# Returning the inverted blocks on another queue, an unbroken inversion, and a later split of the second weight matrix

## What was changed

Four things. The return of the blocks from `td_dram` moves from ScalarE's list to SyncE's, between the two stores and the loads from `wd_dram`. The steps 5 to 14 of `invert`, which `x_low` stood in the middle of, become one group ahead of it. VectorE's `join_y1` moves ahead of the third slice's `leaky` and the second's `low`. And `w_out` is split in eight parts of 2 instead of six of 3 and less, from the seventh part (6) on during the first piece, behind `u_in(0)` on ScalarE; those parts are loaded by GpSimd's queue, the odd parts of `w_out` are staged in `x2` instead of `uT`, and the wait for all parts moves from `join_y2(0)` to the first `raw`.

```diff
--- before.py
+++ after.py
@@ -109,16 +109,20 @@
 
         x2T = {m: uT[:].rearrange("p i t -> p (i t)")[:, 0:6 * P].rearrange("p (j t) -> p j t", j=3) for m in range(NCH - 1)}
 
-        FO = 3
+
+        FO, LATE = 2, 6
         parts = [("in", j, 1024 * h) for j in range(2) for h in range(2)] + [("rest", 0, 0)]
         parts += [("out", f, min(FO, NF - f)) for f in range(0, NF, FO)]
-        stages = (hraw[:].rearrange("p k h t -> p (k h t)"), uT[:].rearrange("p i t -> p (i t)"))
-        landed = [sum(32 if kind == "rest" else 16 for kind, _, _ in parts[c % 2:c + 1:2]) for c in range(len(parts))]
+        stages = (hraw[:].rearrange("p k h t -> p (k h t)"), uT[:].rearrange("p i t -> p (i t)"),
+                  x2[:].rearrange("p s n -> p (s n)"))
+        landed = [sum(32 if kind == "rest" else 16 for kind, _, _ in parts[(c % 2) + (LATE if c >= LATE else 0):c + 1:2])
+                  for c in range(len(parts))]
+        in_part = lambda c: w_part[c % 2 + (2 if c >= LATE else 0)]
 
         def staged(c):
 
             kind, i, n = parts[c]
-            stage = stages[c % 2]
+            stage = stages[0 if c % 2 == 0 else 1 if kind == "in" else 2]
             if kind == "in":
                 return stage, lambda x: win[x][:, i, n:n + 1024]
             if kind == "rest":
@@ -154,7 +158,7 @@
         l_stored, a_loaded, w_stored, w_loaded = sem("l_stored"), sem("a_loaded"), sem("w_stored"), sem("w_loaded")
         init, zeroed, padded = sem("init"), sem("zeroed"), sem("padded")
         pads, ti_loaded, t_stored = sem("pads"), sem("ti_loaded"), sem("t_stored")
-        w_part = [sem("w_part_even"), sem("w_part_odd")]
+        w_part = [sem("w_part_even"), sem("w_part_odd"), sem("w_part_even_late"), sem("w_part_odd_late")]
         gate_in, w_high, w_low = sem("gate_in"), sem("w_high"), sem("w_low")
         h_raw, h_leaky, h_high = sem("h_raw"), sem("h_leaky"), sem("h_high")
         x_made, x_high, x_ready = sem("x_made"), sem("x_high"), sem("x_ready")
@@ -254,8 +258,24 @@
                                           wgate[0:kn, j, :], start=(j == 0), stop=(j == 2))
             mm.then_inc(lg_made, 1)
 
+        def load_part(eng, c):
+            kind, i, n = parts[c]
+            raw_, _ = staged(c)
+            if c >= 2:
+                eng.wait_ge(w_low, c - 1)
+            if kind == "in":
+                eng.dma_start(raw_, w_in[i * P:i * P + P, n:n + 1024]).then_inc(in_part(c), 16)
+            elif kind == "rest":
+                for h in range(2):
+                    eng.dma_start(raw_[halves[h]].rearrange("k (g c) -> k g c", c=P),
+                                  w_in[2 * P:DM, :].rearrange("k (g h c) -> h k g c", h=2, c=P)[h]).then_inc(in_part(c), 16)
+            else:
+                eng.dma_start(raw_, w_out.rearrange("(f p) n -> p f n", p=P)[:, i:i + n]).then_inc(in_part(c), 16)
+
         def raw(act, m, i):
             act.wait_ge(h_made, NS * m + i + 1)
+            if NS * m + i == 0:
+                act.wait_ge(w_low, len(parts))
             if NS * m + i >= 2:
                 act.wait_ge(hT_out, NS * m + i - 1)
             nc.scalar.copy(hraw[:, i % 2], ps[:, HH:HH + 2, 0:2 * P]).then_inc(h_raw, 1)
@@ -336,9 +356,16 @@
                              la[:].rearrange("p s t -> p (s t)")).then_inc(t_stored, 16)
                 sp.dma_start(wd_dram.rearrange("j y q s t -> (j y q) (s t)"),
                              lw[:].rearrange("p s t -> p (s t)")).then_inc(w_stored, 16)
-                sp.wait_ge(w_stored, 16 * p + 16)
+                sp.wait_ge(t_stored, 16 * p + 16)
                 if p:
                     sp.wait_ge(ut_made, p)
+                for j in (0, 2, 1):
+                    for ty in range(2):
+                        q0 = HP * ty + SUB * j
+                        at = SUB * (j // 2)
+                        to = t32[q0:q0 + SUB, :, SUB:2 * SUB] if j == 1 else ti[q0:q0 + SUB, :, at:at + SUB]
+                        sp.dma_start(to, td_dram[j, ty].rearrange("q s t -> s q t")).then_inc(ti_loaded, 16)
+                sp.wait_ge(w_stored, 16 * p + 16)
                 for j in (1, 3, 0, 2):
                     to = (xf, wi)[j % 2]
                     for si in range(2):
@@ -416,16 +443,21 @@
                 pool.wait_ge(w_high, c + 1)
                 nc.gpsimd.tensor_tensor(place(1), raw_, place(0).bitcast(F32), ALU.subtract).then_inc(w_low, 1)
 
-            for c in range(8):
+            for c in range(5):
                 part_low(c)
+            load_part(pool, 6)
             pool.wait_ge(t1_made, 4)
             load_w(2)
-            for c in range(8, len(parts)):
-                part_low(c)
+            part_low(5)
+            load_part(pool, 7)
             pool.wait_ge(t3_made, 2)
             pool.wait_ge(w_loaded, NLOAD * 16)
             pool.wait_ge(ti_loaded, NTURNED * 16)
             load_b(1)
+            for c in range(6, len(parts)):
+                part_low(c)
+                if c + 2 < len(parts):
+                    load_part(pool, c + 2)
 
             for n in range(NCH - 1):
                 p = n + 1
@@ -799,21 +831,10 @@
                     act.wait_ge(x_made, p)
                 nc.scalar.copy(gn, ps[:, S0:S0 + 2, :].rearrange("p o (q t) -> p o q t", t=C)[:, :, :, 0:D]).then_inc(gn_out, 1)
 
-            def from_blocks(p):
-                act.wait_ge(t_stored, 16 * p + 16)
-                for j in (0, 2, 1):
-                    for ty in range(2):
-                        q0 = HP * ty + SUB * j
-                        at = SUB * (j // 2)
-                        to = t32[q0:q0 + SUB, :, SUB:2 * SUB] if j == 1 else ti[q0:q0 + SUB, :, at:at + SUB]
-                        act.dma_start(to, td_dram[j, ty].rearrange("q s t -> s q t")).then_inc(ti_loaded, 16)
-
             def join_y2(p):
                 act.wait_ge(y2_made, p + 1)
                 if p:
                     act.wait_ge(p_made, 2 * p)
-                else:
-                    act.wait_ge(w_low, len(parts))
                 nc.scalar.copy(y2.rearrange("p (y m) t -> p y m t", y=2),
                                ps[:, S0:S0 + 2, 0:256].rearrange("p y (m t) -> p y m t", m=8)).then_inc(y2_out, 1)
 
@@ -844,23 +865,9 @@
                 act.wait_ge(s_made, n + 1)
                 nc.scalar.copy(sn[:], cols(S1, HP)[:, :, 0:D]).then_inc(sn_out, 1)
 
-            def load_part(c):
-                kind, i, n = parts[c]
-                raw_, _ = staged(c)
-                if c >= 2:
-                    act.wait_ge(w_low, c - 1)
-                if kind == "in":
-                    act.dma_start(raw_, w_in[i * P:i * P + P, n:n + 1024]).then_inc(w_part[c % 2], 16)
-                elif kind == "rest":
-                    for h in range(2):
-                        act.dma_start(raw_[halves[h]].rearrange("k (g c) -> k g c", c=P),
-                                      w_in[2 * P:DM, :].rearrange("k (g h c) -> h k g c", h=2, c=P)[h]).then_inc(w_part[c % 2], 16)
-                else:
-                    act.dma_start(raw_, w_out.rearrange("(f p) n -> p f n", p=P)[:, i:i + n]).then_inc(w_part[c % 2], 16)
-
             def part_high(c):
                 raw_, place = staged(c)
-                act.wait_ge(w_part[c % 2], landed[c])
+                act.wait_ge(in_part(c), landed[c])
                 nc.scalar.copy(place(0), raw_).then_inc(w_high, 1)
 
             def load_gate():
@@ -869,20 +876,19 @@
 
             def two_parts(c):
                 part_high(c)
-                if c + 2 < len(parts):
-                    load_part(c + 2)
-                if c + 1 < len(parts):
-                    part_high(c + 1)
-                    if c + 3 < len(parts):
-                        load_part(c + 3)
+                if c < 4:
+                    load_part(act, c + 2)
+                part_high(c + 1)
+                if c < 4:
+                    load_part(act, c + 3)
 
             def x_in(m):
                 act.wait_ge(x_made, m + 1)
                 nc.scalar.copy(xT[0][:].rearrange("p j t -> p (j t)"), two(HH)[:, 0:6 * P]).then_inc(x_high, 1)
 
             wa_in(0)
-            load_part(0)
-            load_part(1)
+            load_part(act, 0)
+            load_part(act, 1)
             load_gate()
             two_parts(0)
             two_parts(2)
@@ -890,18 +896,19 @@
             act.wait_ge(init, NINIT)
             bks_in(0)
             gn_in(0)
+            r_in(0)
             two_parts(4)
-            r_in(0)
-            two_parts(6)
-            from_blocks(0)
-            two_parts(8)
-            part_high(10)
             join_y2(0)
             join_x64(0)
             for n in range(NCH):
                 p, m = n + 1, n - 1
                 more, dense = p < NCH, n > 0
                 u_in(n)
+                if n == 0:
+                    two_parts(6)
+                    two_parts(8)
+                    two_parts(10)
+                    part_high(12)
                 if dense:
                     raw(act, m, 7)
```

(6 more changed lines are left out.)

## The program it belongs to

```python
# recurrence over 768 steps, 32 (batch, head) pairs, state 40 x 40
for t in range(S):
    y[t]  = r[t] @ state
    Sa    = state @ a[t]
    state = state * w[t] - outer(Sa, b[t]) + outer(v[t], k[t])
# dense layer on the 3072 rows of y (320 wide), then eight experts, one per row
h = x @ w_in                      # 320 -> 2048
x = max(0.01 * h, h) @ w_out      # 2048 -> 320
e = argmax(x @ w_gate)            # of 8
out = gate * (max(x @ w1[e], 0) @ w2[e])
```

## The kernel as it stood

| | |
|---|---|
| time, median of 3 runs | 1311.64 us (1311.41 to 1319.06) |
| the profiled execution: time, span | 1319.58 us, 1317.8 us |
| TensorE busy | 1155.6 us, 88% |
| VectorE, ScalarE, GpSimd busy | 52%, 29%, 17% |
| mean granted TensorE clock | 0.91 |
| TensorE busy between 205 and 880 us (repeated pieces) | 624.97 of 675 us, mean clock 0.93 |
| TensorE busy between 60 and 130 us (first piece) | 48.78 of 70 us, mean clock 0.65 |
| one part of `w_out`, 960 columns: ScalarE, GpSimd | 0.99 us, 2.20 us |

### Profiler output for the unedited kernel

The page is one execution under the profiler, slowest core; times in us unless marked ns, Lnnn a source line. Parts: engine busy times, 40 slices in busy tenths (PEclk is TensorE's granted clock), DMA queues, the critical chain, the costliest instruction groups (busy, mean ns, idle before and its releaser), DMA issues. The chain is left out here.

```text
span 1317.8 us, 43879 instructions
## 1 busy us (share of the span) xinstructions
PE 1155.6 (88%) x19697; PEld 918.2 (70%) x19697; DVE 687.2 (52%) x1124; ACT 381.1 (29%) x596; POOL 223.2 (17%) x235
## 2 busy tenths in 40 slices
PE   3368898989899898989999898989955999999996
PEld 3267797978789787878889797879853444444443
DVE  5536565646656565656656565643334444444441
ACT  1312232232323232232313223232210433433331
POOL 7421111110111111020111110000001123222321
PEclk8657898989999898989989898999975999999998
DMA  8442323130222323031232312020667001100110
GB/s 144 100 62 42 46 41 57 32 62 10 53 43 52 46 41 57 11 68 24 51 45 41 57 33 45 7 51 3 238 179 264 20 27 34 36 31 31 35 30 5
DMA packets 107471, 74.19 MB, mean 56 GB/s; under 512 B 76558, under 2 KB 97041, under 8 KB 107282
## 3 DMA queue, kind: packets, MB, share of 16 engines
q0 software_dynamic: 11136, 32.13, 13.7%
q1 hardware_dynamic: 72418, 32.79, 9.8%
q10 hardware_dynamic: 23728, 6.44, 2.5%
HBM read 58.73 MB, written 13.24 MB: 55 GB/s over the span
## 5 line engine op out<-in xcount | busy, mean ns | idle before, releaser
L293 DVE SCALAR_TENSOR_TENSOR hraw<-hraw 128x512 f32<-128x512 f32 x96 | 65.8, 685 | 173.9 <-ACT hraw L261 173.9
L261 ACT COPY hraw<-cps 128x512 f32<-128x512 f32 x96 | 56.2, 585 | 323.0 <-PE cps L221 323.0
L234 PE MATMUL cps<-wout_high,hT_high 128*128 128x320 f32 x384 | 136.1, 355 | 0.1
L1762 PE MATMUL ey_ps<-w,ehT 128*64 x448 | 126.9, 437 | 2.1 <-DVE ew2b L1847 2.1
L217 PE MATMUL cps<-xT_high,win_high 128*128 128x256 f32 x384 | 120.1, 313 | 9.4 <-ACT hraw L261 8.8
L1764 PE MATMUL ey_ps<-ew2b,ehT 128*64 128x320 f32 x448 | 126.9, 437 | 0.0
L234 PE MATMUL cps<-wout_low,hT_high 128*128 128x320 f32 x384 | 125.6, 327 | 0.0
L234 PE MATMUL cps<-wout_high,hT_low 128*128 128x320 f32 x384 | 125.4, 327 | 0.0
L217 PE MATMUL cps<-xT_high,win_low 128*128 128x256 f32 x384 | 110.4, 287 | 0.0
L217 PE MATMUL cps<-xT_low,win_high 128*128 128x256 f32 x384 | 110.2, 287 | 0.0
L1762 PEld LDWEIGHTS ey_ps<-w,ehT 128*64 128x64 f32 x448 | 61.9, 138 | 68.0 <-issue 19.7
(11 more groups left out here) (231 smaller groups left out, 2481.6 us busy)
## 6 DMA issues: line engine op xcount, KB each, us to landing
w<-in_moe_w SPq DMA_DIRECT2D x8, 1280.0 KB, 14.1
w<-in_moe_w SPq DMA_DIRECT2D x8, 1024.0 KB, 11.8
wa<-in_w POOLq DMA_DIRECT2D x12, 320.0 KB, 6.9
wa<-in_a POOLq DMA_DIRECT2D x12, 320.0 KB, 8.1
bk<-in_b POOLq DMA_DIRECT2D x24, 160.0 KB, 4.5
bk<-in_k POOLq DMA_DIRECT2D x24, 160.0 KB, 4.9
rv<-in_r POOLq DMA_DIRECT2D x24, 160.0 KB, 4.6
rv<-in_v POOLq DMA_DIRECT2D x24, 160.0 KB, 4.9
```

The source lines that it names most:

```text
L234: mm = nc.tensor.matmul(ps[:, OO + s, 0:DM], hT[y][:, i % 2, h, s * P:s * P + P], wout[x][:, 2 * i + h, :], start=(i == 0 and h == 0 and ( ...
L261: nc.scalar.copy(hraw[:, i % 2], ps[:, HH:HH + 2, 0:2 * P]).then_inc(h_raw, 1)
L293: nc.vector.scalar_tensor_tensor(out=hraw[:, i % 2], in0=h, scalar=SLOPE, in1=h, op0=ALU.mult, op1=ALU.max).then_inc(h_leaky, 1)
L1762: nc.tensor.matmul(y_ps[halves[0], s % 2, 0:DM], hT[:, half, f, 0:HT], wt["w2"][:, bass.ds(e, 1), half * 4 + f, :], start=first, stop=last)
```

## A guess before measuring

TensorE was taken to set the pace, busy 93% in the repeated pieces. From 1312 us, 11 x 6.9 = 76 us and 8 us for the first piece came off: 1228, rounded to 1230 us, 8 times in 10 between 1208 and 1262.

## Measured

Faster: a run takes 6.6% less time than it did.

The changed kernel takes 1227.56 us (median of 4 runs, 1224.95 to 1232.61) against 1313.25 us of the kernel before (4 runs): a ratio of 0.9345, 95% interval 0.9302 to 0.9388. The profiled execution took 1224.95 us with a span of 1223.2 us. Between the two profiled executions the gain is 94.6 us, more than the 85.7 us between the medians, since the profiled execution of the kernel before (1319.58 us) was slower than the four timed ones. The figures by piece come from the two profiles and may be too large by as much.

What follows compares the result with a forecast made beforehand.

Steps and rivals of the forecast that it cites:

- main mechanism forecast for the repeated pieces: First join of the inverse: return issued by SyncE about 1.7 us behind the store, so TensorE's wait goes in 11 pieces.
- The wait costs twice: TensorE at the first join: idle time of 4.4 us, then a slow clock costing 4 us, in each piece.
- the idle time: TensorE's wait for the returning blocks before the first join: 4.4 us saved in each of 11 pieces.
- the clock's share: Stretch behind the first join, granted clock 0.50 for some 9.6 us: 4 us saved in each piece.
- new waits on VectorE: Repeated pieces: waits on VectorE that the slow clock had covered, 1.5 us taken off the gain of each piece.
- The unbroken inversion: Repeated pieces: inversion ends about 4 us earlier, helping the blocks land near 425, ahead of TensorE at 431.6.
- The first piece: First join could start near 59 instead of 74.22, but ScalarE's weight splitting limits the gain to 8 us.
- seven late parts of the weights: First piece, ScalarE ahead of its copy of the state: from 83 on about 7.5 us a pair, ending near 107.
- The strongest other way: Clock falls regardless, second join waits as long as the first did, split delays first piece 6 us: 1318 us; no separate chance.

## Review

### Why the prediction was right, term by term

Forecast were 1230 us, between 1208 and 1262; measured were 1227.6 us, 0.9345 of the time before (0.9302 to 0.9388). The main mechanism forecast for the repeated pieces is the one found. That the number came within 3 us is in part luck: the sizes of three terms were off, with opposite signs.

**The main cause.** The solved blocks come back through DRAM to the first join of the inverse. ScalarE issued that return 9.6 us behind the store, since it stood behind the third copy of the dense layer in its list, and TensorE, which sets the pace, sat idle for 4.4 us in each of 11 pieces and then ran at half its clock. On SyncE's queue the return is issued 1.75 us behind the store and the wait is gone. With this move alone the kernel took 1248.8 us, 64.9 of the 86 us less. With all the rest of the change kept and the return put back on ScalarE it took 1303.8 us.

**The wait costs twice: right.** The forecast counted the idle time and the slow clock behind it as two terms. In the profile a piece went from 74.7 to 67.0 us, 4.2 us of it idle time and 3.5 us busy time on the same matmuls. With the wait left in place but filled by 34 matmuls whose result is not used, the granted clock behind it was 1.00 where it had been 0.50, in all 11 pieces, and the time 1288.9 us, 24.8 us less with more work. So idle time ahead of the stretch lowers the clock, and nothing in the stretch does. 0.50 and 1.00 are the two levels, 1.2 and 2.4 GHz. The Trainium skill, in "TensorE: Matmul & The Clock Gate", section "HAM oscillation — how this bites in real kernels", tells of a kernel in which a wait for DMA returns with every tile and the clock drops each time. The traces here agree, with 0.50 behind each wait of 4.2 to 4.6 us in the kernel before and 1.00 in its place once the wait is filled or gone.

**Mis-sized: the clock's share.** It was put at 4 us a piece: half of a stretch of 9.6 us in the fifth piece, and a little off for the others. For that piece 4 is about right. From the start of the first join to the start of the third it took 10.06 us, and the same work took 5.83 us in the changed kernel, 4.2 less. But that piece is one of five in which the clock stayed low that long. In the other six the stretch took 8.0 to 8.5 us. Both kinds are in the timeline of TensorE in the kernel before:

```profile
211.48 1.93 PE L532 MATMUL cps<-ti,lt 64*64 64x32 f32 x64 [4.56 <-DMA t<-td_dram]
219.90 2.08 PE L551 MATMUL cps<-wi,y 64*64 64x32 f32 x64
436.33 1.93 PE L532 MATMUL cps<-ti,lt 64*64 64x32 f32 x64 [4.32 <-DMA t<-td_dram]
446.39 2.08 PE L551 MATMUL cps<-wi,y 64*64 64x32 f32 x64
```

The mean loss in this stretch is 3.3 us, and 2.4 us in the profile of the kernel with the return put back, where only one of 11 pieces took 10 us. So the clock's share differs from one profiled execution to the next with the same wait ahead of it, and one piece is too few to size it. Over a whole piece the profile gave 3.5 us, and filling the wait gave back 2.3 (medians) to 3.1 (profiles).

**Mis-sized, and for another reason than thought: new waits on VectorE.** 1.5 us a piece were taken off for them. In the full change there are none (no wait of TensorE in the repeated pieces is above 0.7 us but for one of 1.5 us that no releaser explains), because the change also puts `y1`, which the second join needs, ahead of two instructions of the dense layer on VectorE. With only the return moved they were there: 1.1 us at the second join in each piece, a period of 69.1 instead of 67.0 us. Moving `y1` as well brought the time to 1234.8 us, 14.0 us less. The forecast has no term for this part of the diff; it is the second cause.

The terms of a repeated piece add up so: 0.5 us too much for the clock, 0.2 us too much for the idle time and 1.5 us too much taken off leave 7.7 us in the profile against 6.9 forecast. The profiled execution of the kernel before took 6 us more than the median, so that the whole gain is 94.6 us between the profiles and 85.7 between the medians. The forecast of 84 us was too small beside the profiles and hits the medians. One small reading was off too: TensorE was put as free for the first join at 431.6 us, and its wait there began at 432.0, which changes no term.

**The unbroken inversion: less than thought.** It was named as one reason why the blocks would be there in time. With the return and the join moved and the weights split as before, the kernel took 1234.8 us without it and 1234.5 us with it. Without it the eight loads of the other half of the blocks (from `wd_dram`) came late for the second join in 3 of 9 pieces, by 1.1 us at most. With only the return moved, it brought 6.8 us (1248.8 to 1242.0). 3.9 of the 6.6 us that the profiles show for ten pieces are busy time on the same matmuls, at a mean clock that was below 1.00 in five pieces and then in one. What holds the clock up there stays open.

**The first piece: its steps missed, its sum held.** This was luck. The first join was put near 59 us and started at 55.2. The forecast passed over the second join in this piece. It waited 7.7 us, to 64.8, for the eight loads from `wd_dram`, which SyncE issues behind the return: with the return put back on ScalarE and the same loads of weights beside them, they were issued 1.9 us sooner and the second join started at 59.1. The seven late parts of the weights were put from 83 us on at 7.5 us a pair. The first was rounded at 86.6, and a pair took 6.1 us. Thus the copy of the state behind them came at 105.5, where about 107 was forecast, 9.0 us sooner than before against 8 forecast.

Nor does the gain need the full set of changes. The first copy of the dense layer, which ends this piece, came at 125.06 us before and at 115.70 with the full change. It came at 117.75 with the weights split as before and all else changed, and at 113.47 with the weights split as before and only the return and the join moved. It came at 113.68 with the return put back on ScalarE and the rest of the change kept. There the later split leaves fewer parts of the weights ahead of the return in ScalarE's list, which issues it at 51.6 us instead of 64.3. So moving the return and splitting the weights later both bring this gain, by an earlier return, and they don't add up. What the later split adds to the moved return, at most the 7 us between 1234.5 and 1227.6, was not settled, as the runs of the two kernels overlap.

**The strongest other way.** It had the clock fall in this stretch whatever the wait, the second join wait for the loads queued on SyncE as long as the first had, and the split hold up the first piece by 6 us, for 1318 us. The clock stayed at 1.00. The second join waited for those loads in the first piece alone, and the first piece became shorter.

### What to carry to other kernels

A load that only waits for a store belongs in the list of an engine that stands at that store, not behind compute of another stage that happens to sit ahead of it. Here the return came 1.75 us behind its store in SyncE's list and 9.6 us in ScalarE's. Whether an earlier place in ScalarE's own list would have done as well was not run. Look also at what the moved load now stands ahead of: in the first piece the second join waited 7.7 us for the eight loads issued behind it.

Count a wait of the engine that sets the pace together with what the clock does behind it, and size that from all pieces, not from one. It can be tested by filling the wait with unused matmuls, before any better schedule is written. When such a wait is taken away, look at the next join of the same chain: what was hidden behind it, here one instruction on VectorE placed 1.1 us too late, is worth moving in the same change.

### What was not expected of the hardware

Behind a wait of 4.3 us the clock stood at 0.50 for some 10 us, from about 436 to 446 us, though TensorE was busy throughout: the low clock lasted over twice as long as the wait that brought it. In six of the 11 pieces it lasted about 6.8 us, behind waits of much the same length (4.2 to 4.6 us). A wait of 1.1 us, at the second join with only the return moved, brought no drop in any piece.

The kernel before has a second drop in the same piece, where TensorE had no idle time. Windows of TensorE's busy time and clock, before:

```profile
415.00:417.00 2.00, 2.00 (x20) 1.32 (x17) 0.00 (x0) 1.92 (x6) 0.00 (x0) 1.00 0.05 11
417.00:419.00 2.00, 2.00 (x16) 1.92 (x17) 1.31 (x3) 0.80 (x2) 0.00 (x0) 0.98 0.00 0
419.00:421.00 2.00, 2.00 (x11) 2.00 (x10) 1.86 (x5) 0.79 (x1) 0.00 (x0) 0.50 0.00 0
421.00:423.00 2.00, 2.00 (x68) 1.64 (x66) 1.33 (x4) 0.79 (x1) 0.00 (x0) 0.66 0.00 0
```

It lies on the transposes that start at 418.4 us and the 64 small matmuls behind them, right behind the 12 small matmuls of the gate. From 418.4 us to the next slice of the dense layer these took 4.6 us. In the changed kernel the same instructions took 3.2 us (from 377.3 us on), and its windows from 370 to 385 us show 1.00. The changed kernel isn't free of such drops: two of its ten pieces have a mean clock of 0.97 and 0.98, the others 1.00, against 0.93 in nine of ten before. No run was made to find what brings them.
